# Low halves of the masked Gram matrices: VectorE in four pieces instead of GpSimd in two

### Which function is being tuned?

```python
for t in range(S):
    kt, vt, bt = (k_n[:, :, t], v[:, :, t], beta[:, :, t, None])
    y[:, :, t] = np.einsum('bhd,bhde->bhe', q[:, :, t], state)
    v_old = np.einsum('bhde,bhd->bhe', state, kt)
    state = state + bt[:, :, :, None] * np.einsum('bhd,bhe->bhde', kt, vt - v_old)
...
h = x @ w_in
g = h * (1.0 / (1.0 + np.exp(-h)))
x = g @ w_out
```

### What does the change do?

The two GpSimd instructions (128 partitions x 1024 elements each) that make `apl` are taken out. VectorE makes the same values in four instructions of half that size (four heads each): the A parts at steps 10 and 11, the P parts at steps 12 and 13. The counts that others wait for go from 2 to 4 a unit. The step-11 piece stands between the diagonal blocks and the negated copy, the step-13 piece ahead of `start_z`.

```diff
+        QUARTERS = (slice(0, H // 2), slice(H // 2, H))
...
             def apply_ia(d):
 
                 pe.wait_ge(s_w0, d.n + 1)
-                pe.wait_ge(s_apl, 2 * d.n + 2)
+                pe.wait_ge(s_apl, 4 * d.n + 4)
...
-            def low_a(u):
-                pool.wait_ge(s_aph_a, u.n + 1)
-                nc.gpsimd.tensor_tensor(apl[u.p][:, :, 0:C], ap32[:, :, 0:C], aph[u.p][:, :, 0:C],
-                                        ALU.subtract).then_inc(s_apl, 1)
-
-            def low_p(u):
-                pool.wait_ge(s_aph_p, u.n + 1)
-                nc.gpsimd.tensor_tensor(apl[u.p][:, :, C:], ap32[:, :, C:], aph[u.p][:, :, C:],
-                                        ALU.subtract).then_inc(s_apl, 1)
...
-            low_a(first)
-            low_p(first)
...
-                    if x and s == 10:
-                        low_a(x)
-                    if x and s == 11:
-                        low_p(x)
...
             def mask(x, i):
 
                 if i == 0 and x.n:
-                    dve.wait_ge(s_apl, 2 * x.n)
+                    dve.wait_ge(s_apl, 4 * x.n)
...
+            def low_a(x, part):
+                dve.wait_ge(s_aph_a, x.n + 1)
+                nc.vector.tensor_tensor(apl[x.p][:, part, 0:C], ap32[:, part, 0:C], aph[x.p][:, part, 0:C],
+                                        ALU.subtract).then_inc(s_apl, 1)
+
+            def low_p(x, part):
+                dve.wait_ge(s_aph_p, x.n + 1)
+                nc.vector.tensor_tensor(apl[x.p][:, part, C:], ap32[:, part, C:], aph[x.p][:, part, C:],
+                                        ALU.subtract).then_inc(s_apl, 1)
...
             start_z(first)
+            for part in QUARTERS:
+                low_a(first, part)
+            for part in QUARTERS:
+                low_p(first, part)
...
                     if u and s == 12:
                         right_side(u)
+                    if x and s in (10, 11):
+                        low_a(x, QUARTERS[s - 10])
+                    if x and s in (12, 13):
+                        low_p(x, QUARTERS[s - 12])
                     if x and s == 13:
                         start_z(x)
```

### What did one profiled run look like?

The page is one execution under the profiler, slowest core; times in us unless marked ns, Lnnn a source line. Parts: engine busy times, 40 slices in busy tenths (PEclk is TensorE's granted clock), DMA queues, the critical chain, the costliest instruction groups (busy, mean ns, idle before and its releaser), DMA issues.

```text
span 2381.2 us, 49884 instructions
## 1 busy us (share of the span) xinstructions
PE 2230.3 (94%) x21222; PEld 1395.2 (59%) x21222; DVE 974.5 (41%) x1619; ACT 716.4 (30%) x1388; POOL 470.3 (20%) x550
## 2 busy tenths in 40 slices
PE   3589999999999979996999999999999999999999
PEld 2477777777777845553555555555555555555555
DVE  6766666666665322321232222222223322222222
ACT  3555555555555411110111111111111111111111
POOL 6334444433443325443000000000000000000000
PEclk9699999999999989998999999999999999999999
DMA  2211111101100210010000001001001000000000
GB/s 85 75 22 22 22 22 22 22 16 22 22 15 6 108 54 0 0 53 0 0 27 26 0 0 53 0 0 53 0 0 53 0 0 0 0 0 0 27 26 26
DMA packets 92632, 52.46 MB, mean 22 GB/s; under 512 B 75696, under 2 KB 89008, under 8 KB 92112
## 3 DMA queue, kind: packets, MB, share of 16 engines
q1 hardware_dynamic: 89632, 44.14, 6.5%
q10 hardware_dynamic: 2864, 6.30, 0.7%
HBM read 45.72 MB, written 4.72 MB: 21 GB/s over the span
## 4 chain that ended last, share of the span: by engine, by line
PE 79%; issue 8%; POOL 6%; DVE 5%; ACT 2%; POOLq 0%; DMA 0%; DVEq 0%; SPq 0%
PE pC L685 13%; PE pP L672 13%; PE pZ L672 13%; PE pM L588 7%; PE pM L602 7%; PE pA L685 7%; PE pB L685 7%; PE pP L449 2%; POOL sums L835 2%; PE pP L434 2%; PE pC L418 1%; DVE ad L1117 1%; PE pZ L453 1%; DVE IP L1130 1%; POOL psum L826 1%
## 5 line engine op out<-in xcount | busy, mean ns | idle before, releaser
L672 PE MATMUL pP<-x,wf 128*128 x1728 | 408.1, 382 | 31.8 <-DVE h L1274 31.6
L1033 ACT ACTIVATE h<-pP 128x512 f16<-128x512 f32 x192 | 114.7, 597 | 973.4 <-PE pP L672 973.4
L672 PE MATMUL pZ<-x,wf 128*128 x1728 | 405.2, 380 | 0.0
L685 PE MATMUL pC<-wf,h 128*128 128x384 f16 x2304 | 382.2, 326 | 0.0
L685 PEld LDWEIGHTS pC<-wf,h 128*128 128x128 f16 x2304 | 225.4, 98 | 149.0
L672 PEld LDWEIGHTS pP<-x,wf 128*128 128x128 f16 x1728 | 169.7, 98 | 233.2 <-DVE h L1274 32.5
L672 PEld LDWEIGHTS pZ<-x,wf 128*128 128x128 f16 x1728 | 169.4, 98 | 205.2 <-issue 2.2
L1274 DVE SCALAR_TENSOR_TENSOR h<-pP,h 128x512 f16<-128x512 f32 x192 | 132.8, 691 | 280.4 <-ACT h L1033 280.4
L1274 DVE SCALAR_TENSOR_TENSOR h<-pZ,h 128x512 f16<-128x512 f32 x192 | 132.8, 691 | 238.4 <-ACT h L1033 238.4
L588 PE MATMUL pM<-x,wf 128*128 128x256 f16 x1728 | 223.9, 277 | 5.8 <-DVE g L1191 5.5
L602 PE MATMUL pM<-h,wf 128*128 128x256 f16 x1728 | 215.4, 274 | 0.6 <-DVE g L1191 0.6
(11 more groups left out here) (179 smaller groups left out, 2404.5 us busy)
## 6 DMA issues: line engine op xcount, KB each, us to landing
stage<-in_moe_w SPq DMA_DIRECT2D x16, 1536.0 KB, 10.0
k_in<-in_k SPq DMA_DIRECT2D x24, 192.0 KB, 3.7
x<-in_q SPq DMA_DIRECT2D x24, 192.0 KB, 3.5
v_in<-in_v SPq DMA_DIRECT2D x24, 192.0 KB, 2.8
out<-out_sb SPq DMA_DIRECT2D x5, 768.0 KB, 3.5
x<-in_moe_w_in ACTq DMA_DIRECT2D x1, 3072.0 KB, 12.2
x<-in_moe_w_out ACTq DMA_DIRECT2D x1, 3072.0 KB, 13.0
out<-out_sb SPq DMA_DIRECT2D x1, 576.0 KB, 3.0
```

The costliest lines, as they stand in the source:

```text
L672: ins = pe.matmul(pH[f % 2][:, :], a, m, start=kd == 0 and i == 0, stop=kd == KD - 1 and i == 2)
L685: ins = pe.matmul(dst[:, 0:DM], a, m, start=f == 0 and i == 0, stop=f == FT2 - 1 and i == 2)
L1033: nc.scalar.activation(hbuf[:, 0, f, :], pH[f % 2][:, :], ACT.Relu).then_inc(s_hh_ready, 1)
```

### How fast was the old version?

| | before |
|---|---|
| median of 3 runs | 2384.86 us (2382.82 to 2385.31) |
| time of the profiled execution | 2382.92 us |
| its span | 2381.2 us |
| TensorE matmul busy | 2230.3 us (94%) |
| VectorE busy | 974.5 us (41%) |
| ScalarE busy | 716.4 us (30%) |
| GpSimd busy | 470.3 us (20%) |
| granted TensorE clock, mean | 0.981 |

### What did the forecast say?

The prediction took TensorE's delta-rule stops for VectorE's late negated copy as the bound: about 19 us gained over 23 units, less 3 us, leaves 16 us, so 2369 us, range 2361 to 2380.

### What happened to the run time?

The kernel now needs 0.7% less time.

The kernel after the change takes 2367.47 us (median of 4 runs, 2366.22 to 2370.12) against 2385.02 us before in the same comparison: ratio 0.993, 95% interval 0.9913 to 0.9947. That is 17.5 us less, inside the stated range and 1.5 us from the predicted time. The span of the profiled execution goes from 2381.2 to 2366.3 us.

The account below looks back on a forecast made before the run.

Parts of the forecast that it names:

- What made TensorE wait before: Delta-rule stage: TensorE stops before each unit's last merge for VectorE's late negated copy, 1.52 or 0.89 us, 23.0 us in all.
- The pair of additions after: VectorE's two diagonal-block additions: from 2.87 us to about 1.2 us, 0.6 us each, once GpSimd's long instructions leave.
- The gain per unit: Negated copy before the last merge: 1.0 us earlier in one kind of period, 0.7 us in the other.
- the price of the one moved subtraction: VectorE's step-11 piece, always ahead of the negated copy: about 0.65 us, by the 691 ns of a comparable instruction.
- 19 us less 3: TensorE's gain over 23 units, about 19 us, less 3 us taken off, leaving 16 us.
- The 3 us taken off for the first units and the crowded end of a unit: First units gain little, and the two later pieces crowd VectorE before the next unit's first masked copy: 3 us off.
- The forecast's way to the other side, 2401 us,: Additions stay slow behind GpSimd's remaining subtractions; step-10 and step-11 pieces add 16 us over 24 units; slower: chance 0.06.

### Why was the prediction right?

**What made TensorE wait before: right.** The forecast said that TensorE stopped once a unit, ahead of the unit's last merge, for VectorE's negated copy, and that the copy was late because the two diagonal-block additions ahead of it were held by GpSimd's long subtractions (2.87 us for the pair). With those subtractions left on GpSimd and only made to start after the additions, the pair took 0.85 us, both merge waits (1.52 and 0.89 us) were zero and the kernel took 2352.8 us, against 2383.1 us before. That is the main cause of the measured gain: VectorE instructions that read two SBUF operands no longer stand behind 2.1 to 2.3 us GpSimd instructions. In the changed kernel the pair fell from 2.87 to 1.18 or 0.85 us, which brought 11.9 us by way of shorter merge waits. It is not that GpSimd has less to do: with its work unchanged, in four instructions of half the size, the kernel took 2358.2 us.

The Trainium skill, page "SBUF — State Buffer", section "Summary: rules for kernel authors", says that when a VectorE instruction has two SBUF inputs and a GpSimd instruction reads SBUF, the one that issues second is blocked until the first is done. The traces here agree: 2.87, 2.04 and 0.85 us for the same pair, with GpSimd instructions of 2.31 us, of 1.3 us and none beside the additions.

**The pair of additions after: right.** About 1.2 us was forecast. Measured were 1.18 us in the periods that hold the second dense layer (second-layer periods) and 0.85 us in those that hold the first (first-layer periods), where GpSimd ran beside only its first 0.1 us.

**The gain per unit: mis-sized, in both directions.** Forecast were 1.0 us in second-layer periods and 0.7 us in first-layer ones. Measured were 0.25 us (the wait went from 1.52 to 1.27) and 0.89 us (to zero). The term that was mis-sized is the price of the one moved subtraction (of four) that stands between the additions and the copy, here called the piece: 0.65 us was taken from an instruction with one input in PSUM, and no such instruction lengthened beside GpSimd. The copy itself shows it, in the kernel before:

```profile
310.60 1.09 POOL L774 TENSOR_TENSOR sl<-s_all,sh 128x384 f16<-128x384 f32 x1
310.84 0.69 DVE L1136 TENSOR_SCALAR IP<-pP 64x512 f16<-64x512 f32 x1
```

The piece has both inputs in SBUF; in second-layer periods GpSimd's `kbl` subtraction, which used to come after the long ones, now starts just ahead of it, and the piece takes 1.29 us. With that subtraction held back until after the copy the piece took 0.69 us, the wait fell to 0.67 us and the kernel to 2359.9 us. The forecast had thought of GpSimd's short subtractions against the additions alone.

**What was left out and filled the sum: TensorE's clock, in part luck.** The forecast was 19 us less 3. Its prices make 17.0 us for the twenty periods between the merges of units 3 and 23. The trace gives 15.9 us there:

- 9.0 us over the first fourteen periods. The merge of unit 17 came at 590.34 us and not at 599.03, although that of unit 3 had come 0.33 us later than before.
- 2.9 us of shorter merge waits in the last six.
- 4.0 us more in these six, where the merges of units 17 and 23 moved 6.9 us closer together. These 4.0 us are the clock's.

So the mechanism that was forecast brought 11.9 us where 17.0 were reckoned. The kernel before had three short dips of the granted clock to the lower level (0.50, 1.2 GHz) at about 600, 664 and 728 us, in both of its profiles. At each, TensorE had just stopped twice: 0.92 and 0.89 us at the first two, 0.51 and 1.30 us at the third, for ScalarE's copy of X and then for the merge. After the change, and in the five variants with an edit, the clock stayed at 1.00 from 550 to 800 us.

The whole kernel gained 14.9 us in the spans of the two profiled executions and 17.5 us in the medians; the 2.6 us between them no trace shows. That it came within 1.5 us of the forecast is therefore luck in part: 0.75 us too little in every second period was for the most part made up by the 4.0 us of the clock and by the 0.19 us more in the periods between. The same two stops stood in every first-layer period before 600 us without a dip, so they are not the whole condition. That shorter merge waits kept the clock up fits all six changed kernels; no run varied the stops alone, and this part is not shown.

**The 3 us taken off for the first units and the crowded end of a unit: about right in sum.** At the forecast's prices the first three units would have given some 2.5 us; they gave nothing. Their merge waits were 3.54, 3.10 and 3.54 us before and 4.66, 2.85 and 4.14 us after, 1.5 us more, and the merge of unit 3 came 0.33 us later. The granted clock also differed there (means of 0.78 and 0.51 over 62 to 94 and 94 to 125 us before, 0.87 and 0.56 after), and no run separates the two. Behind the merge of unit 23 another 0.7 us were lost. At the end of a unit nothing was lost: TensorE's wait for `g32` (VectorE's product in the first layer, which the second reads) at the start of a second-layer period was 0.2 us in all. There is no room to spare, though. With the piece moved behind the copy in every period, TensorE waited 0.81 us for `g32` once a pair of periods, and only 0.45 of 1.27 us were gained; moved in second-layer periods alone, it gave all of it (62.42 to 61.11 us a pair).

**The forecast's way to the other side, 2401 us,** needed GpSimd's short subtractions to hold the additions as the long ones had. They did hold something, but for 0.3 us on the additions and 0.6 us on the piece, in every second period only.

### What carries over to other kernels?

When a VectorE instruction takes several times its least duration in the trace, look at what GpSimd runs at that moment and count both instructions' SBUF inputs; then first reorder or cut GpSimd's instructions so that none starts just ahead of VectorE work on the critical path. Here one semaphore wait on GpSimd brought 30 us, and moving the work to VectorE 17.5 us, since the moved work stood on the same path and could be held itself. Price an instruction by a row with its operands in the same memories, not only of the same size.

### What did the runs show of the hardware?

- A VectorE subtraction f16 <- f32, f16 of 128x512 with both inputs in SBUF took 0.68 us alone and up to 1.44 us beside GpSimd. VectorE instructions with an input in PSUM did not lengthen: the negated copy took 687 to 695 ns all through the kernel before, also while GpSimd's subtraction ran over it.
- It works both ways: GpSimd's `sl` subtraction took 0.91 us alone and 1.36 us beside VectorE's pieces, and, from unit 4 on, its half-size pieces took 1.15 to 1.35 us where half of a long one would be 1.06 us. The two engines take turns, instruction by instruction: of two VectorE additions in a row, the second was held by the GpSimd instruction that had got in between (2.25 us of 2.87).
- TensorE's granted clock fell to 0.50 for a few microseconds after two stops of 0.5 to 1.3 us each in an otherwise busy stretch, at the same three places in both executions of the kernel before. The same stops earlier in the kernel were followed by no fall.
